# Storing split operands from GpSimd's queue instead of SyncE's

### Which function is being tuned?

```python
attn_out = _attn_ref(**attn_kwargs)                  # 4 batches, 8 heads, 576 tokens, window 128, ALiBi bias
x = np.ascontiguousarray(attn_out.transpose(0, 2, 1, 3)).reshape(B * S, H * D)    # 2304 x 512
x = _moe_ref(x=x, **moe_kwargs)                      # 8 experts, d_ff 1024, Sinkhorn routing, 8 iterations
return _moe2_ref(x=x, **moe2_kwargs)

# in _moe_ref, for each of 8 experts
    h = np.maximum(x @ w1[e], 0.0)
    ye = h @ w2[e]
    out += P[:, e:e + 1] * ye
# in _moe2_ref
    h = x @ w_in
    g = h * np.cos(h)
    return (g @ w_out).astype(np.float32)
```

### What was edited?

The helper that stored an operand from SyncE's program, its calls and the table that spread them over attention's blocks are gone. GpSimd waits for its own subtraction and issues the store itself, with the same source, target and semaphore. It builds operands 0 and 1 in one plain loop. SyncE's program holds loads only, and asks for slots P1, P2 and P6 of the first period before it waits for the last scores. The order in which GpSimd builds is the same.

```diff
--- before.py
+++ after.py
@@ -240,10 +240,6 @@
 
             return sum(slot[4] for slot in pt_slots(g))
 
-
-        PIECES = {10: ((0, 0), (0, 1)), 11: ((0, 2),), 12: ((0, 3),), 13: ((0, 4), (0, 5)), 14: ((0, 6), (1, 0), (1, 1)),
-                  15: ((1, 2),)}
-
         block = ctx.enter_context(nc.Block())
 
 
@@ -261,12 +257,6 @@
             def load_w2(unit):
                 sp.wait_ge(w1_ok, PRODUCTS * (unit + 1))
                 load_w(wB, unit)
-
-            def store_operand(n, q):
-                g = PRODUCTS * n + q
-                sp.wait_ge(op_ok, g + 1)
-                sp.dma_start(scratch[n // PAIR_TILES][n % PAIR_TILES, BUILD[q], :, :],
-                             staged[:, g % 2, :, :, :].rearrange("p s c n -> p (s c n)").bitcast(F32)).then_inc(op_out[g % 2], 16)
 
             def load_slot(p, t, i, mlp=0, built=None):
 
@@ -311,27 +301,18 @@
                 load_v(m)
                 if m == 5:
                     load_w2(0)
-                for n, q in PIECES.get(m, ()):
-                    store_operand(n, q)
             load_w1(1)
 
             sp.wait_ge(bias_ok, 1)
+            for i in (P1, P2, P6):
+                load_slot(0, 0, i, built=0)
             sp.wait_ge(scored, 3 * BLOCKS)
-            for i in (P1, P2, P6, P3, P5):
+            for i in (P3, P5):
                 load_slot(0, 0, i, built=0)
-            for q in range(3, 5):
-                store_operand(1, q)
             sp.wait_ge(biased, ALL)
             load_slot(0, 0, P7, built=0)
             load_slot(0, 0, P4, built=0)
-            for q in range(5, PRODUCTS):
-                store_operand(1, q)
-            for i, q in ((P1, None), (P2, 0), (P6, None), (P3, 1), (P5, None), (P7, 2), (P4, None)):
-                load_slot(1, 1, i, built=1)
-                if q is not None:
-                    store_operand(2, q)
-            for q in range(3, PRODUCTS):
-                store_operand(2, q)
+            load_operands(1, 1, built=1)
             load_operands(2, 2, built=2)
             load_operands(PAIR_TILES, 0)
             load_w2(1)
@@ -346,30 +327,12 @@
             last = (MOE_UNITS - 1) * PAIR_TILES
             load_operands(last + 1, 1)
             load_w1(MOE_UNITS)
-            for i in (P1, P2, P6, P3, P5):
-                load_slot(last + 2, 2, i)
-            store_operand(3, 0)
-            load_slot(last + 2, 2, P7)
-            store_operand(3, 1)
-            load_slot(last + 2, 2, P4)
-            for q in range(2, PRODUCTS):
-                store_operand(3, q)
+            load_operands(last + 2, 2)
             load_operands(last + 3, 0, 1, built=3)
             load_w2(MOE_UNITS)
-            for q in range(3):
-                store_operand(4, q)
             load_w1(MOE_UNITS + 1)
-            load_slot(last + 4, 1, P1, 1, built=4)
-            load_slot(last + 4, 1, P2, 1, built=4)
-            for q in range(3, PRODUCTS):
-                store_operand(4, q)
-                load_slot(last + 4, 1, BUILD[q - 1], 1, built=4)
-            load_slot(last + 4, 1, P4, 1, built=4)
-            store_operand(5, 0)
-            for q in range(1, PRODUCTS):
-                store_operand(5, q)
-                load_slot(last + 5, 2, BUILD[q - 1], 1, built=5)
-            load_slot(last + 5, 2, P4, 1, built=5)
+            load_operands(last + 4, 1, 1, built=4)
+            load_operands(last + 5, 2, 1, built=5)
             load_operands(last + 6, 0, 1)
             load_w2(MOE_UNITS + 1)
             for u in range(MOE_UNITS + 1, UNITS):
@@ -478,6 +441,9 @@
                 pool.wait_ge(op_hi, g + 1)
                 nc.gpsimd.tensor_tensor(staged[:, g % 2, 1, :, :], src, staged[:, g % 2, 0, :, :].bitcast(F32),
                                         ALU.subtract).then_inc(op_ok, 1)
+                pool.wait_ge(op_ok, g + 1)
+                nc.gpsimd.dma_start(scratch[n // PAIR_TILES][n % PAIR_TILES, i, :, :],
+                                    staged[:, g % 2, :, :, :].rearrange("p s c n -> p (s c n)").bitcast(F32)).then_inc(op_out[g % 2], 16)
 
             nc.gpsimd.memset(wg_pad[:, :, :], 0.0).then_inc(const_step, 1)
             pool.wait_ge(wg_in, 16)
@@ -493,12 +459,9 @@
                 w2_chunk(0, c)
             for c in (2, 3):
                 w2_chunk(0, c)
-            for m in range(8, BLOCKS):
-                for n, q in PIECES.get(m, ()):
+            for n in range(2):
+                for q in range(PRODUCTS):
                     make_operand(n, q)
-            for q in range(3, PRODUCTS):
-                make_operand(1, q)
-
             for q in range(3):
                 make_operand(2, q)
             pool.wait_ge(sk_pmax, 1)
```

### What does the profiler show before the change?

One profiled execution on the slowest core, in us unless ns is written; L12 is line 12 of the kernel. 1 busy time (PEld: TensorE's weight loads), 2 busy tenths in 40 slices (PEclk: granted clock), 3 DMA queues, 4 the chain that ended last, 5 costly groups with the idle time before them and its releaser, 6 DMA issues.

```text
span 2032.8 us, 33080 instructions
## 1 busy us (share of the span) xinstructions
PE 2013.4 (99%) x11030; PEld 1799.4 (89%) x11030; DVE 993.8 (49%) x2054; ACT 690.7 (34%) x1657; POOL 677.6 (33%) x642
## 2 busy tenths in 40 slices
PE   8999999999999999999999999999999999999999
PEld 6778889899899898998998998999989888898998
DVE  6763554553343443433434433434434357766666
ACT  7752122122221221221222222212212354655655
POOL 4456414141422223141424222231414687423210
PEclk9999999999999999999999999999999999999999
DMA  5586654553644644644635545545446578644644
GB/s 161 160 295 258 256 236 160 208 230 153 242 189 179 235 194 172 237 173 193 246 147 231 208 173 223 208 159 237 189 178 258 199 300 305 257 175 192 235 156 155
DMA packets 99147, 424.99 MB, mean 209 GB/s; under 512 B 28432, under 2 KB 28432, under 8 KB 93968
## 3 DMA queue, kind: packets, MB, share of 16 engines
q1 hardware_dynamic: 99088, 424.20, 54.4%
HBM read 386.42 MB, written 37.75 MB: 209 GB/s over the span
## 4 chain that ended last, share of the span: by engine, by line
PE 96%; DVE 2%; issue 1%; ACT 1%; DMA 0%; DVEq 0%; SPq 0%; ACTq 0%
PE bank L636 33%; PE bank L653 31%; PE mix_bank L653 16%; PE mix_bank L636 9%; PE bank L548 2%; PE mix_bank L586 2%; PE bank L569 1%; PE bank L599 1%; DVE h_lo L1179 1%; PE bank L670 0%; PE mix_bank L599 0%; DVE probs L955 0%; DVE h_turn L1165 0%; DVE sums L972 0%; DVE h_gate L1172 0%
## 5 line engine op out<-in xcount | busy, mean ns | idle before, releaser
L636 PE MATMUL bank<-ring,w 128*128 128x384 f32 x3960 | 723.0, 336 | 4.8 <-issue 2.6
L636 PEld LDWEIGHTS bank<-ring,w 128*128 128x128 f32 x3960 | 692.1, 188 | 11.9 <-issue 3.7
L653 PE MATMUL bank<-w,h_hi 128*128 128x512 f32 x1920 | 593.0, 390 | 0.8 <-DVE h_lo L1179 0.8
L813 ACT ACTIVATE h_turn<-bank 128x384 f32<-128x384 f32 x360 | 176.4, 490 | 1025.0 <-PE bank L636 1023.5
L653 PEld LDWEIGHTS bank<-w,h_hi 128*128 128x128 f32 x1920 | 359.4, 188 | 73.3 <-DVE h_lo L1179 1.2
L653 PE MATMUL bank<-w,h_lo 128*128 128x512 f32 x960 | 375.1, 391 | 0.0
L653 PE MATMUL mix_bank<-w,h_hi 128*128 128x512 f32 x960 | 297.2, 391 | 2.9 <-DVE h_lo L1179 2.9
L430 POOL CAST w<-raw 128x512 fp32r<-128x512 f32 x80 | 51.8, 647 | 619.2 <-PE bank L636 619.2
L1085 DVE SCALAR_TENSOR_TENSOR h_lo<-bank,h_hi 128x384 fp32r<-128x384 f32 x288 | 159.5, 554 | 155.5 <-ACT h_hi L818 151.0
L636 PE MATMUL mix_bank<-ring,w 128*128 128x384 f32 x1080 | 216.7, 335 | 0.0
L1108 DVE SCALAR_TENSOR_TENSOR y<-bank,route,y 128x512 f32 x168 | 120.3, 751 | 197.2 <-PE bank L653 195.7
(11 more groups left out here) (111 smaller groups left out, 1757.4 us busy)
## 6 DMA issues: line engine op xcount, KB each, us to landing
ring<-operands SPq DMA_DIRECT2D x420, 768.0 KB, 8.1
operands<-staged SPq DMA_DIRECT2D x42, 768.0 KB, 4.4
raw<-in_wA SPq DMA_DIRECT2D x20, 1024.0 KB, 10.4
raw<-in_wB SPq DMA_DIRECT2D x20, 1024.0 KB, 6.4
k_raw<-in_kT SPq DMA_DIRECT2D x16, 288.0 KB, 2.9
q_raw<-in_qT SPq DMA_DIRECT2D x16, 288.0 KB, 3.3
out<-y SPq DMA_DIRECT2D x18, 256.0 KB, 2.8
vv<-in_v SPq DMA_DIRECT2D x32, 128.0 KB, 2.8
```

Source lines behind the costliest of these rows:

```text
L636: last = nc.tensor.matmul(bank[4 * f + PRODUCT_BANK[i]][:, 0:TOK], w1[:, i, w, c, fs], ring[:, i, x, c, :], start=(c == 0 and s == 0 and i ...
L653: last = nc.tensor.matmul(bank[Y_BANK[SUB * j + n]][:, :], h[:, j, f, ns], w2[:, w, f, :], start=(f == order[0] and s == 0), stop=(f == or ...
L813: nc.scalar.activation(h_turn[:, j, f, :], bank[src][:, 0:TOK], ACT.Copy, scale=scale).then_inc(kept, 1)
```

### How fast was the old version?

| | |
|---|---|
| median of three runs | 2034.61 us (2033.88 to 2034.83) |
| the profiled execution | 2034.59 us, span 2032.8 us |
| TensorE matmul busy | 2013.4 us (99%) |
| VectorE / ScalarE / GpSimd busy | 993.8 / 690.7 / 677.6 us |
| DMA | 424.99 MB, mean 209 GB/s |
| slots loaded | 420 of 768 KB, 8.1 us from issue to landing |
| operands stored | 42 of 768 KB, 4.4 us from issue to landing |

### What happened to the run time?

The edit hardly moved the run time (+0.21%).

The kernel got slower: 2039.49 us median (2037.06 to 2041.63, nine runs) against 2034.83 us for the kernel before in the same runs; ratio 1.0021, 95% interval 1.0012 to 1.0030. The forecast was 2031.5 us, in a range of 2028.5 to 2036.0.

A forecast was written before the change was run, and what follows sets the result against it. The prediction took TensorE to bound the kernel, busy 2013.4 of 2032.8 us. From 2034.6 us it took 2.6 for gaps and 1.5 for the clock, and added 1 for shared DMA engines: 2031.5 us, range 2028.5 to 2036.0.

The forecast's parts named there:

- TensorE bounds the kernel, and the loop over units has no stores, so the change acts only at its ends: Whole kernel: TensorE busy 2013.4 of 2032.8 us; the change can act only near 80 to 200 and 1640 to 1720 us.
- GpSimd has room: it waited 41.9 us for stores to land: GpSimd, whole span: issuing 42 stores fits into 41.9 us of waiting, up to 9.6 at a time; it will build earlier.
- The other way out that it named: Second and third token pairs: late operands cost TensorE 0.2 us per store, 8 us, for 2043 us; slower by over 0.2%: 0.16.
- At the hand-over the first slots come 3 us sooner, which ends both gaps of TensorE and keeps its clock up: 4.1 us: Attention to first unit: slots about 3 us sooner end gaps of 1.83 + 0.79 = 2.6 us; the clock staying up gives 1.5.
- About 1 us for stores and loads that share the DMA engines without an order: DMA engines: about 1 us taken off the gain, as stores and loads now share them without an order.
- The waits for VectorE's h_lo near 1700 us go on: Near 1700 us: TensorE's waits for h_lo, 2.9 us in all, beside GpSimd's building, continue; no gain given.

The follow-up runs named there:

- run 48: Not a follow-up run: the words say that TensorE ran 48 matmuls without a break at that place in the kernel before.
- the one with the tail put back: The changed kernel with the stores of operands 3 to 5 back on SyncE, in their old order among the loads; 2034.81 us, ratio 1.0001.
- the one with the head put back: The changed kernel with operands 0 to 2 stored by SyncE again, with the old order and loads; 2039.72 us, ratio 1.0027.

### Why was the prediction wrong?

**The main cause.** GpSimd pays for every store that it issues, 0.57 us of its time and 0.30 us of waiting for its own subtraction, and at the end of the experts' stage (1640 to 1725 us) it has too little slack to pay from. There it builds the last two sets of operands (the sums of blocks of x that TensorE's products read), and TensorE soon needs them. One of the last set (P3, the fifth built and the fourth used) was stored 8.15 us later than before and asked for 6.7 us later. TensorE, which had run 48 matmuls there without a break, stood 0.77 + 2.08 = 2.85 us and ran the next 24 in 5.99 us instead of 4.26, at half the clock for part of them. Two runs show it. With only the stores of the last three sets (21 operands) put back on SyncE the kernel took 2034.81 us, ratio 1.0001 (0.9992 to 1.0010). And with every store left on SyncE, but GpSimd issuing an 8 KB transfer for each of those 21 operands, it took 2041.17 us, ratio 1.0032 (1.0022 to 1.0043).

**"TensorE bounds the kernel, and the loop over units has no stores, so the change acts only at its ends": right.** From 300 to 1640 us the two kernels stay 1.1 us apart.

**"GpSimd has room: it waited 41.9 us for stores to land": this step failed.** The prediction put the issuing of 42 stores at nothing for this reason. But 41.9 us is a sum over the whole span, and only 4.6 us of it lie between 1640 and 1745 us, where 14 stores at 0.87 us make 12 us. At the first of these stores the changed kernel was already 3.6 us late; eleven stores later, at P3, 8.15 us (11 x 0.87 less the 4.6 us of slack would be 5.0 more). The prediction looked at the late stage for VectorE's waits, and gave no cost to operands that come late there. The other way out that it named, issuing that makes operands late, is what happened, but in one place, the last set, where it supposed 0.2 us for each of 42 stores, and at 4.7 us instead of 8.

**"At the hand-over the first slots come 3 us sooner, which ends both gaps of TensorE and keeps its clock up: 4.1 us": the first half right, the gain absent.** The first slot was asked for 3.2 us sooner, the wait of 1.83 us before the first product went, and the first twelve matmuls took 2.73 us instead of 3.90. But a wait of 0.79 us before one later product became 0.58 + 1.08 us before two. The DMA engines were full from 140 to 150 us (share 1.02 at 425 GB/s; before, 1.00 at 388): what is asked for sooner there does not all land sooner, and by the trace the fifth slot landed at 149.9 us against 150.4. The clock was not kept either. The half clock, 1.2 GHz, came behind the 1.83 us stand before (granted 0.83 over 140 to 150 us) and behind the 1.08 us stand after (0.83 over 150 to 160). The gain was also eaten from ahead: attention ended 1.2 us later. With GpSimd storing only the first three sets, and the tail as before, the ratio was 1.0001. The traces agree: at 300 us TensorE was between 0.4 us ahead of and 1.8 us behind the kernel before in the five profiles in which GpSimd stores the first three sets, and between 0.5 us ahead and 2.1 us behind in the four others in which SyncE does. So the 1.1 us of this one trace can't be put down to the change.

**"About 1 us for stores and loads that share the DMA engines without an order": not resolved.** Two kernels had part of GpSimd's sums cut short to make room. The one in which GpSimd issued small transfers and SyncE the stores had a ratio of 1.0018, the one in which GpSimd issued the real stores, on the software queue, 1.0016; the intervals overlap almost wholly.

**"The waits for VectorE's h_lo near 1700 us go on": they shrank in the trace.** They came to 3.7 us between 1640 and 1745 us in the kernel before and to 1.7 us in the changed one, and TensorE was 1.4 us better off by 1712 us. The loss behind it was larger.

**What was refuted on the way.** The change also made SyncE ask for the last two sets in the order in which TensorE uses them instead of that in which GpSimd builds them, and in the trace the load of P5 (built third, used fifth) waits behind that of P3. With the build order restored the kernel took 2039.68 us (ratio 1.0019): TensorE then waited 3.06 us for P3 alone.

**What stays open.** Taking 10.5 us of sums out of GpSimd's work in the changed kernel did not undo the loss (2038.85 us, and 2037.80 us with the build order). Part of the reason is shown: the freed time became 8.5 us of waiting for two staging buffers, and TensorE itself came 3.5 and 4.4 us sooner to the last set's period while P3 could start only 2.4 and 1.6 us sooner, so that it stood 3.8 and 3.6 us for slots in these two profiles. With SyncE's stores, the same short sums and the small transfers gave 2036.84 us, against 2032.66 us with the short sums alone: the issuing still cost about 4 us. In the one profile of it no slot was waited for; there the loss lay in waits near 1680 us for h_lo, the part of the hidden values that VectorE forms. That the issuing also shifts GpSimd's work against VectorE's is likely from this, but one profile, of a slower execution (2040.35 us), doesn't show how much of the 4.7 us is of that kind. The run with the small transfers and whole sums may overstate the price of issuing alone, since SyncE there asks for each slot only behind the next store. A third staging buffer wasn't tried.

### What carries over to other kernels?

Slack is read from the stretch where the work is moved to, not from the sum over the span: ask of the engine that takes over a job how long it waited in the last periods before its product is used. Moving a DMA issue off an engine that computes nothing (0.32 us of SyncE's) onto GpSimd, which computes, cost GpSimd about 0.9 us per transfer here, at 8 KB as at 768 KB, and that adds up where a chain of several transfers has a deadline. Asking sooner gained nothing here where the DMA engines were already full: the wait moved from the first slot to later ones.

### What did the runs show of the hardware?

- A transfer issued by GpSimd kept it busy 573 ns for 768 KB and 557 ns for 8 KB. The Trainium skill (DMA: Bandwidth & Descriptors, section SWDGE vs HWDGE vs iDMA) says that for transfers issued from GpSimd one of its own cores computes the descriptors, where SyncE's are made by hardware; the busy rows on GpSimd and the queue "software_dynamic" agree with it.
- VectorE's small operation on `sums` (10 elements a partition, attention stage) took longer where GpSimd built operands back to back: in this stretch GpSimd waited 16.5 us for stores to land in the kernel before, and not at all in the changed one. Groups by line on VectorE, 75 to 136 us, in turn the kernel before, the changed one, the one with the tail put back, and the one with the head put back:

```profile
L972 DVE TENSOR_SCALAR sums<-sums 128x10 f32<-128x10 f32 x7 | 4.8, 684 | 0.0
```

```profile
L935 DVE TENSOR_SCALAR sums<-sums 128x10 f32<-128x10 f32 x7 | 7.7, 1102 | 0.0
```

```profile
L964 DVE TENSOR_SCALAR sums<-sums 128x10 f32<-128x10 f32 x7 | 7.6, 1087 | 0.0
```

```profile
L962 DVE TENSOR_SCALAR sums<-sums 128x10 f32<-128x10 f32 x7 | 3.3, 477 | 0.0
```

  The mean is 1102 and 1087 ns with GpSimd issuing its stores in that stage, 684 and 477 ns with SyncE doing it. All ten profiles fall so: 1085 to 1102 ns in five, 477 to 684 ns in the other five. TensorE was 1.1 to 1.5 us later at 133 us in the former, and 0.7 us earlier to 0.4 us later in the latter. The Trainium skill (SBUF — State Buffer, section Who interferes with whom) says that VectorE's `tensor_scalar` can take the port pair that it shares with GpSimd, and that whichever starts second blocks for the whole instruction. The rows fit that; no run isolated it.
- A stand of TensorE (idle time before a matmul) of 1.08, 1.83 or 2.08 us was followed by a stretch at 1.2 GHz: behind the 1.83 us in the kernel before the granted clock was 0.83 over 140 to 150 us, behind the other two in the changed kernel it was 0.83 over 150 to 160 us and 0.91 over 1720 to 1740 us. The stretch behind 2.08 us cost 1.7 us, so that a short wait can cost near double its own length. It isn't so everywhere: the same trace of the kernel before has a stand of 1.27 us at 255 us, with the clock at 1.00 behind it.
